# Attention with f on ScalarE and a scan clamped by its seed, routing constants on GpSimd, a shorter end of routing

### What is the reference?

```python
f = 1.0 / (1.0 + np.exp(-f_logit))            # B, H, S, D = 4, 8, 768, 48
for t in range(S):                            # gated linear attention
    state = f[:, :, t, :, None] * state + k[:, :, t] (outer) v[:, :, t]
    y[:, :, t] = q[:, :, t] @ state
x = y as [3072, 384]
# first MoE: 8 experts of 384 tokens each; (token, expert) pairs are taken in
# descending order of x @ w_gate until each token has an expert with room
out[mask_e] = np.maximum(x[mask_e] @ w1[e], 0) @ w2[e]       # F = 1024
h = out @ w_in                                               # F = 2048
result = (h * np.cos(h)) @ w_out
```

### What does the change do?

In attention, f moves from GpSimd to ScalarE. The backward scan takes the larger of product and seed instead of their sum, with the seed at the least value instead of zero, so the separate clamp goes; GpSimd copies the total from the scan for the minimum that is kept. Two instead of four products of the identity follow a chunk's other products, at another place. The last chunk's carried part of the outputs is issued after the scores. The constants of routing are made on GpSimd during attention instead of on VectorE after it. The end of routing computes in bfloat16 and in fewer steps. There are more identity products before the experts' first products, and the last two slots of the last expert are ordered by token tile.

```diff
-    FILL = 4
+    FILL = 2
-    WARM = 10
+    WARM = 16
+    WARM_TOKENS = 4
...
             for n in range(NT):
-                pool.wait_ge(tanh_done, n + 1)
-                if n >= 1:
-                    pool.wait_ge(b_done, n)
-                nc.gpsimd.tensor_scalar(f_tokens, zqk[:, n % SLOTS, 0], 0.5, 0.5, ALU.mult, ALU.add).then_inc(f_done, 1)
-                if n == SLOTS:
+                pool.wait_ge(after_done, n + 1)
+                if n % NC == 0 and n > 0:
+                    pool.wait_ge(lowest_done, n // NC + 1)
+                nc.gpsimd.tensor_copy(total[:, n % NC], after[:, :, 0]).then_inc(total_kept, 1)
+                if n == 3:
                     route_constants()
+                if n == 5:
+                    levels()
+                if n == 7:
+                    coarse_constants()
+                if n == 9:
+                    next_constants()
...
                 nc.scalar.activation(z, z, ACT.Tanh, scale=0.5).then_inc(tanh_done, 1)
+                n = bi * NC + c
+                if isinstance(n, int) and n == 0:
+                    act.wait_ge(scans_ready, 1)
+                else:
+                    act.wait_ge(b_done, n)
+                act.wait_ge(tanh_done, n + 1)
+                nc.scalar.activation(f_tokens, z, ACT.Copy, bias=0.5, scale=0.5).then_inc(f_done, 1)
...
-            nc.vector.memset(seed[:, :, 0:C], 0.0)
+            nc.vector.memset(seed[:, :, 0:C], LEAST)
...
                     dve.wait_ge(kt_done, n)
-                nc.vector.tensor_tensor_scan(flat(after)[:, ::-1], f[:, 1:][:, ::-1], seeds[:, ::-1], 0.0, ALU.mult, ALU.add).then_inc(after_done, 1)
+                    dve.wait_ge(total_kept, n)
+                nc.vector.tensor_tensor_scan(flat(after)[:, ::-1], f[:, 1:][:, ::-1], seeds[:, ::-1], 0.0, ALU.mult, ALU.max).then_inc(after_done, 1)
                 dve.wait_ge(after_done, n + 1)
-                nc.vector.tensor_scalar(total[:, c], after[:, :, 0], LEAST, None, ALU.max).then_inc(over_done, 1)
-                dve.wait_ge(over_done, 2 * n + 1)
-                nc.vector.reciprocal(over[:, :, 0], total[:, c]).then_inc(over_done, 1)
-                dve.wait_ge(over_done, 2 * n + 2)
+                nc.vector.reciprocal(over[:, :, 0], after[:, :, 0]).then_inc(over_done, 1)
+                dve.wait_ge(over_done, n + 1)
...
-                        nc.vector.tensor_tensor(sdec[:, 1 - s], state[:], total[:, c + 1, :, None].to_broadcast([P, NP, D]), ALU.mult).then_inc(sdec_done, 1)
+                        nc.vector.tensor_tensor(sdec[:, 1 - s], state[:], after[:, :, 0:1].to_broadcast([P, NP, D]), ALU.mult).then_inc(sdec_done, 1)
...
-                        route_constants()
...
-            next_constants()
             a_round(2, COARSE, 1, 1)
...
-            then(nc.vector.tensor_copy(pos_i[:], pos[:]))
-            nc.vector.tensor_single_scalar(hl_i[:, 0, :], pos_i[:], 7, ALU.logical_shift_right)
-            then(nc.vector.tensor_single_scalar(hl_i[:, 1, :], pos_i[:], P - 1, ALU.bitwise_and))
-            nc.vector.tensor_copy(hl[:], hl_i[:]).then_inc(hl_set, 1)
-            dve.wait_ge(hl_set, 1)
+            then(nc.vector.tensor_scalar(first_row[:], pos[:], (P - 1) / 2.0, P * ROUND, ALU.subtract, ALU.add))
+            nc.vector.scalar_tensor_tensor(lane[:], first_row[:], P * ROUND, pos[:], ALU.subtract, ALU.subtract).then_inc(lane_set, 1)
+            dve.wait_ge(lane_set, 1)
+            nc.vector.tensor_scalar(first_row[:], first_row[:], P * ROUND, None, ALU.subtract).then_inc(first_row_set, 1)
+            dve.wait_ge(first_row_set, 1)
...
-                nc.vector.tensor_tensor(ohl[:, tiles, :], irow[:, None, :].to_broadcast(shape), hl[:, 1, tiles, None].to_broadcast(shape), ALU.is_equal).then_inc(ohl_set, 1)
+                nc.vector.tensor_tensor(ohl[:, tiles, :], lanes[:, None, :].to_broadcast(shape), lane[:, tiles, None].to_broadcast(shape), ALU.is_equal).then_inc(ohl_set, 1)
             dve.wait_ge(idx_sum, 1)
-            then(nc.vector.tensor_copy(idxf[:], idx_ps[:, NT:2 * NT]))
-            then(nc.vector.scalar_tensor_tensor(idxf[:], idx_ps[:, 0:NT], float(P), idxf[:], ALU.mult, ALU.add))
-            nc.vector.tensor_copy(idx[:], idxf[:]).then_inc(idx_set, 1)
+            with nc.allow_low_precision("sums of a tile's first row and a lane are whole numbers under N"):
+                nc.vector.tensor_reduce(idx[:], idx_ps.rearrange("p (a i) -> p i a", a=2), AX.X, ALU.add).then_inc(idx_set, 1)
...
-                if keep_busy:
-                    for i in range(FILL):
-                        nc.tensor.matmul(pt[:, 0:P], ident[:], ident[:], start=True, stop=True)
...
                     if c < NC - 1:
                         pe.wait_ge(ks_done, bi * (NC - 1) + c + 1)
+                    if older:
+                        for i in range(FILL):
+                            nc.tensor.matmul(pt[:, 0:P], ident[:], ident[:], start=True, stop=True)
...
             for t in range(TT):
                 pe.wait_ge(gathered[t], 16)
+                if t > 0:
+                    for i in range(WARM_TOKENS):
+                        nc.tensor.matmul(acc[0][:, 0:P], ident[:], ident[:], start=True, stop=True)
...
+                    if last and j >= M2 - 2:
+                        if j == M2 - 1:
+                            slot(M1 + j - 1)
+                            tokens_out(j - 1, 0)
+                            tokens_out(j - 1, 1)
+                            slot(M1 + j)
+                            tokens_out(j, 0)
+                            tokens_out(j - 1, 2)
+                            tokens_out(j, 1)
+                            tokens_out(j, 2).then_inc(consumed, 2)
```

More of the change, by code:

```diff
@@ L141, in build @@
         partf = sb("partf", [P, 1], where=att)
-        lev_i = sb("lev_i", [P, 1], I32, where=att)
-        grp_i = sb("grp_i", [P, 1], I32, where=att)
         levf = sb("levf", [P, 1], where=att)
@@ L146, in build @@
         grow = sb("grow", [P, P], where=att)
-        irow = sb("irow", [P, P], where=att)
-        tile_no = sb("tile_no", [P, NT], where=att)
+        lanes = sb("lanes", [P, P], BF16, where=att)
+        tile_row = sb("tile_row", [P, NT], where=att)
         big = ExitStack()
@@ L211, in build @@
         pos = sb("pos", [P, NT], where=route)
-        pos_i = sb("pos_i", [P, NT], I32, where=route)
-        hl_i = sb("hl_i", [P, 2, NT], I32, where=route)
-        hl = sb("hl", [P, 2, NT], where=route)
+        lane = sb("lane", [P, NT], BF16, where=route)
+        first_row = sb("first_row", [P, NT], where=route)
         ohl = sb("ohl", [P, NT, P], BF16, where=route)
@@ L217, in build @@
         ohh = sb("ohh", [P, NT, 2, NT], BF16, where=route)
-        idxf = sb("idxf", [P, NT], where=route)
         route.close()
@@ L268, in build @@
         after_done = sem("after_done")
+        total_kept = sem("total_kept")
         over_done = sem("over_done")
@@ L327, in build @@
         vec_round = [sem("next_vec_step"), sem("fine_vec_step")]
-        next_consts = sem("next_consts")
+        levels_made = sem("levels_made")
+        levels_set = sem("levels_set")
         floored_set = sem("floored_set")
@@ L334, in build @@
         last_offset_done = sem("last_offset_done")
-        hl_set = sem("hl_set")
+        lane_set = sem("lane_set")
+        first_row_set = sem("first_row_set")
         ohh1_set = sem("ohh1_set")
@@ L510, in experts @@
             body(E - 1, False, True)
+        f_tokens = f[:, 1:1 + NP * (C + 1)].rearrange("p (j t) -> p j t", t=C + 1)[:, :, 0:C]
         block = ctx.enter_context(nc.Block())
@@ L523, in body @@
                         sp.wait_ge(f_done, n - SLOTS + 1)
-                    for a in range(2):
-                        sp.dma_start(zqk[DP * a:DP * a + rows, s, 0], chunk(n, a, rows)[:, 0]).then_inc(z_loaded[s], 16)
+                    if not first or c != 1:
+                        for a in range(2):
+                            sp.dma_start(zqk[DP * a:DP * a + rows, s, 0], chunk(n, a, rows)[:, 0]).then_inc(z_loaded[s], 16)
                     if not first or c >= SLOTS:
@@ L530, in body @@
                     if first and c == 0:
+                        for a in range(2):
+                            sp.dma_start(zqk[DP * a:DP * a + rows, 1, 0], chunk(1, a, rows)[:, 0]).then_inc(z_loaded[1], 16)
                         sp.wait_ge(pads_set, 1)
@@ L574, in route_constants @@
                 nc.gpsimd.iota(grow[:], pattern=[[1, E], [0, LEVELS]], base=0, channel_multiplier=0, allow_small_or_imprecise_dtypes=True)
-                nc.gpsimd.iota(irow[:], pattern=[[1, P]], base=0, channel_multiplier=0, allow_small_or_imprecise_dtypes=True)
                 nc.gpsimd.iota(lev_row[:], pattern=[[0, E], [1, LEVELS]], base=0, channel_multiplier=0, allow_small_or_imprecise_dtypes=True)
-                nc.gpsimd.iota(tile_no[:], pattern=[[1, NT]], base=0, channel_multiplier=0, allow_small_or_imprecise_dtypes=True)
```

(120 more changed lines are left out.)

### What does the profiler show before the change?

One profiled execution on the slowest core, in us unless ns is written; L12 is line 12 of the kernel. 1 busy time (PEld: TensorE's weight loads), 2 busy tenths in 40 slices (PEclk: granted clock), 3 DMA queues, 4 the chain that ended last, 5 costly groups with the idle time before them and its releaser, 6 DMA issues.

```text
span 876.4 us, 15638 instructions
## 1 busy us (share of the span) xinstructions
PE 812.8 (93%) x5704; PEld 786.5 (90%) x5704; DVE 514.0 (59%) x1088; ACT 448.0 (51%) x816; POOL 96.2 (11%) x116
## 2 busy tenths in 40 slices
PE   5999999667669999999999999999999999999995
PEld 4887878556569999999999999999999999999994
DVE  6999999677632662564266256436615633661662
ACT  2454545334452872593286258328626832862542
POOL 1211112000030002011100201100020120001001
PEclk9999999767779999999999999999999999999998
DMA  8986769950056171443417135341713524160000
GB/s 217 258 223 195 216 203 292 198 105 0 1 119 176 49 144 55 145 81 81 141 41 142 54 144 91 80 151 25 138 54 144 100 74 158 21 132 28 1 1 28
DMA packets 27799, 98.65 MB, mean 113 GB/s; under 512 B 4400, under 2 KB 7472, under 8 KB 25840
## 3 DMA queue, kind: packets, MB, share of 16 engines
q0 software_dynamic: 8480, 40.90, 22.2%
q1 hardware_dynamic: 12656, 46.75, 16.7%
q10 hardware_dynamic: 6624, 10.49, 4.4%
HBM read 88.68 MB, written 9.44 MB: 112 GB/s over the span
## 4 chain that ended last, share of the span: by engine, by line
PE 77%; DVE 15%; issue 4%; ACT 1%; POOL 1%; DMA 1%; DVEq 0%; SPq 0%; ACTq 0%; POOLq 0%
PE ps L1371 23%; PE ps L1372 23%; PE ps L1373 23%; DVE after L912 3%; PE ps L1296 2%; DVE kt L927 2%; DVE b L918 1%; DVE at L952 1%; DVE qt L926 1%; PE ps L1245 1%; PE ps L1217 1%; PE ps L1366 1%; PE ps L1211 1%; PE ps L1204 1%; PE ps L1223 1%
## 5 line engine op out<-in xcount | busy, mean ns | idle before, releaser
L1371 PE MATMUL ps<-m_hi,w_hi 128*128 128x384 f32 x384 | 130.8, 341 | 0.2 <-DVE m_lo L1166 0.2
L1373 PE MATMUL ps<-w_hi,h_lo 128*128 128x384 f32 x384 | 129.7, 338 | 0.0
L1372 PE MATMUL ps<-w_lo,h_hi 128*128 128x384 f32 x384 | 129.3, 337 | 0.0
L1372 PE MATMUL ps<-m_lo,w_hi 128*128 128x384 f32 x384 | 129.1, 336 | 0.0
L1373 PE MATMUL ps<-m_hi,w_lo 128*128 128x384 f32 x384 | 129.0, 336 | 0.0
L1371 PE MATMUL ps<-w_hi,h_hi 128*128 128x384 f32 x384 | 128.8, 335 | 0.0
L1153 DVE SCALAR_TENSOR_TENSOR h_lo<-ps,h_hi 128x384 fp32r<-128x384 f32 x64 | 35.7, 558 | 153.6 <-ACT h_hi L771 153.6
L771 ACT ACTIVATE h_hi<-ps 128x384 fp32r<-128x384 f32 x64 | 31.5, 492 | 147.1 <-PE ps L1373 147.1
L1173 DVE TENSOR_TENSOR h_lo<-turn,h_hi 128x384 fp32r<-128x384 f32 x128 | 70.9, 554 | 57.6 <-ACT h_hi L794 57.6
L804 ACT ACTIVATE turn<-ps,quarter 128x384 f32<-128x384 f32 x128 | 73.8, 577 | 46.2 <-PE ps L1373 46.2
L798 ACT ACTIVATE turn<-turn 128x384 f32<-128x384 f32 x128 | 67.5, 527 | 42.5 <-DVE turn L1183 42.5
(11 more groups left out here) (238 smaller groups left out, 1552.2 us busy)
## 6 DMA issues: line engine op xcount, KB each, us to landing
w_lo<-in_w_dram POOLq DMA_DIRECT2D x16, 1536.0 KB, 11.1
w_raw<-in_w_dram SPq DMA_DIRECT2D x14, 1536.0 KB, 7.0
zqk<-in_zqk_dram SPq DMA_DIRECT2D x42, 192.0 KB, 3.5
w_raw<-in_wfirst_dram SPq DMA_DIRECT2D x24, 256.0 KB, 4.0
w_lo<-in_wfirst_dram POOLq DMA_DIRECT2D x2, 3072.0 KB, 18.5
vin<-in_vpad_dram ACTq DMA_DIRECT2D x22, 256.0 KB, 4.1
x_rows<-y ACTq DMA_DIRECT2D x24, 192.0 KB, 3.4
zqk<-in_zqk_dram SPq DMA_DIRECT2D x42, 96.0 KB, 3.4
```

The source lines that it names most:

```text
L1371: nc.tensor.matmul(out, w[0], x[0], start=first, stop=False)
L1372: nc.tensor.matmul(out, w[0], x[1], start=False, stop=False)
L1373: return nc.tensor.matmul(out, w[1], x[0], start=False, stop=last)
```

### How long did it take before?

| | |
|---|---|
| median of 3 runs | 877.53 us (877.0 to 877.65) |
| profiled execution | 878.09 us, span 876.4 us |
| TensorE matmul busy | 812.8 us, 93% |
| VectorE busy | 514.0 us, 59% |
| ScalarE busy | 448.0 us, 51% |
| GpSimd busy | 96.2 us, 11% |
| chain that ended last | TensorE 77%, VectorE 15%, issue 4% |

### What was expected?

VectorE was taken to set attention's pace after the first batch, TensorE as next floor; savings of 10 + 4 + 2.5 + 1 + 1.8 + 0.5, about 20 us, gave 857.7 us, range 852 to 864 us.

### Did it help?

Faster: a run takes 1.7% less time than it did.

| | before | after |
|---|---|---|
| median | 877.36 us (877.0 to 877.65, 4 runs) | 861.72 us (861.26 to 863.64, 4 runs) |
| profiled execution, span | 876.4 us | 860.2 us |
| ratio to before | | 0.9826, 95% interval 0.9809 to 0.9843 |

A forecast was written before the change was run, and what follows sets the result against it.

The forecast's parts named there:

- The gain of a chunk: In attention, the clamp, kt and qt leave VectorE's queue 0.2 + 0.29 + 0.10, nearly 0.6 us a chunk.
- Attention: In attention, 16 chunks save 0.5 us each and the first five about 0.45 us each, roughly 10 us.
- TensorE as the next floor: In attention, TensorE's round, 6.3 us in the first batch, becomes the floor at 5.7 us with two identity products less.
- The first block of constants: After attention, VectorE's 5.0 us of constants go, but they hide the last chunk's output; 2.5 us counted.
- The second block: After attention, VectorE's second making of constants, 4.05 us, goes wholly as transposes are done by then; 4 us.
- Routing's end: At routing's end, index steps lose about 0.15 us, closing steps 0.4 us, one-hot compares perhaps 0.5 us; summed as 1 us.
- The three closing steps: At routing's end, the closing steps lose 0.4 us.
- The one-hot compares: At routing's end, the three compares, 3.42 us together, may gain a little as bfloat16, 0.5 us.
- Warming: Before the experts, more warming products save 1.8 us, as some eleven first matmuls run at half clock.
- The last slots: At the experts' end, the last scatter starts one product earlier, 0.5 us.
- The way to the slower side: In attention, ScalarE or GpSimd makes a chunk 0.9 us longer, kernel about 889 us; slower given 0.03.

### Why was the prediction right, and where its terms were off?

The forecast was 857.7 us with a range of 852 to 864 us; measured were 861.72 us. The direction and the size hold: 15.6 us of about 20. The terms do not all hold.

**The main cause** is VectorE's round in attention, which became shorter by 0.6 us a chunk in the loop (6.56 to 5.96 us), and 7.8 us of the 16.2 us in the spans are gained by the last backward scan. Most of it is f's place: with f alone moved to ScalarE in the old kernel, kt fell from 889 to 684 ns in the mean, the loop's period from 6.55 to 6.15 us, and the last scan began 5.2 us earlier, at 145.27 instead of 150.43 us. That kernel as a whole took 875.43 us, 0.9989 of before (0.9976 to 1.0002), no gain that can be told: a store of attention's rows landed late (17.0 us) and held back the last chunks' outputs. The changed kernel's store at the same place took 1.9 us. So f's 5.2 us are shown up to the last scan, and that they reach the end of the changed kernel is read from its lead, 7.8 us at that scan and 10.1 us at the last logits. The rest of the loop's gain, 0.18 us a chunk, has the size of the clamp's 0.18 us and 0.02 us of issue; that this is the clamp is argued from the periods, and no kernel with only the clamp taken out was run. The Trainium skill (GPSIMD Engine Reference, Key points) says that GpSimd shares its SBUF interfaces with VectorE, with contention in VectorE's instructions that have two SBUF inputs. By this rule kt and qt are the ones to suffer, and the trace agrees: kt took 1.09 us beside GpSimd's f and 0.69 us beside ScalarE's, and qt, beside f at the turns of the loop, 0.92 us instead of 0.68 us.

**The gain of a chunk, forecast as 0.2 us for the clamp, 0.29 us for kt and 0.10 us for qt.** The total of 0.6 us is what the loop shows, the two terms of the products are not. The forecast set mean lengths (0.89 and 0.70 us) against 0.60 us, which is the distance from qt's start to the next instruction's in the chain. Undisturbed, kt and qt are 0.68 us long. In the mean of all chunks kt lost 0.21 us and qt 0.02 us; in the usual chunk of the loop qt had nothing to lose (0.68 us before as well) and kt lost twice its mean. That the two errors cancelled is luck.

**Attention, forecast 10 us, measured 7.8 us.** The step that failed is the opening. I had every one of the first five chunks gain about 0.45 us. From the fourth scan to the last the gain was 8.9 us (126.2 to 117.4 us for 20 chunks, 5.87 us each, forecast 5.85), but the fourth scan itself began 1.1 us later, at 25.30 instead of 24.19 us. VectorE stood still for 3.87 us before the third scan, because chunk 2's gate logits landed late, with the DMA engines busy for 0.89 of the first 20 us (as before the change). An earlier load of chunk 1 let chunk 1 start 1.5 us sooner and was followed by a chunk 2 that came 1.3 us later; whether that load's new place is the reason wasn't tried, but in both traces with the new place the third scan began at 19.0 or 19.5 us, and in all four with the old place at 17.4 to 18.2 us.

**TensorE as the next floor, forecast at 6.3 us with four identity products and 5.7 us with two.** This step failed. With f on ScalarE and all four products left in, the loop ran at 6.15 us, and taking two away left it at 6.15 us, and the last batch at 5.99 us both times; only the first batch gained, 1.1 us from the fourth scan on, and a slower third chunk left 0.2 us of it. Two products less in the old kernel, with nothing else, measured 879.7 us, a ratio of 1.0036 (1.0012 to 1.0060), slower; its trace has a chunk of 8.42 us with TensorE at a granted clock of 0.50, after 1.83 us without work, and 0.4 us more of kt in two chunks where GpSimd's f now fell beside it. The forecast had the products down as cost alone. I had read a busy engine's period in one batch as its shortest one everywhere. Whether four products would hold up the 5.96 us of the changed loop is open.

**The first block of constants, forecast 2.5 us of its 5.0 us, measured 2.3 us.** The mechanism held: without it the chain runs through the last chunk's outputs, ScalarE's copies and the logits, done at 157.64 us. The size has a part that the forecast didn't name. Before, the last chunk's output was ready at 164.5 us, the constants ended 1.2 us later, and then VectorE stood for another 1.78 us around the load of a flag into a register, with nothing in the profile to wait for, before it took the last logits at 167.52 us. In the changed kernel that load falls into a wait for ScalarE. So 3.0 us went, and the way to the last output became 0.7 us longer (14.8 us from the last backward scan, against 14.1 us).

**The second block, forecast 4 us, measured 2.5 us.** The step "as the transposes are done by then" failed. Before, TensorE's 24 transposes hid behind the constants; now the chain shows them, 1.97 us for eight and 2.48 us for sixteen, at a granted clock of 0.64 from 164 to 169 us, and VectorE waits 1.45 us for the last.

**Constants on GpSimd during attention** cost little and not nothing. Their longest chain, from 61.56 to 71.96 us, held back GpSimd's copy of the total, and the next scan waited 0.46 us for it; the two periods there were 6.31 and 6.41 us, where the same two chunks of the loop's next pass took 5.96 and 6.20 us, so 0.6 us together, in the changed kernel and again in the one with the old warming products.

**The search, not in the forecast, gained 2.2 us** with its work unchanged. Its 210 products took 33.28 instead of 36.10 us, at a granted clock of 0.76 instead of 0.71. Three kernels with the old routing had 45.15, 47.10 and 45.73 us for the stretch against 46.93 us before. The length goes with the granted clock only roughly: 44.7 to 45.7 us at 0.76 to 0.78, 46.9 and 47.1 us at 0.71 and 0.73. That the clock is the reason is argued from TensorE's busy time and not shown. These 2.2 us filled up what other terms lacked, and the forecast total owes its nearness partly to them; that is luck.

**Routing's end, forecast 1 us, measured 0.4 us.** The three closing steps became one, as counted. The one-hot compares took 3.42 us in bfloat16 as in float32; the 0.5 us for them had no row behind it.

**Warming, forecast 1.8 us, measured 0.4 us in the two traces and nothing with the old products put back.** The gain I named is there: the first products run at 0.17 instead of 0.32 us, and 1.9 us come back. But I gave the products no price. They are in TensorE's queue ahead of the tokens' transposes, and the first x_hi came 1.5 us later for them. With the old ten and none between the transposes, the changed kernel took 861.75 us against 861.72 us.

**The last slots, forecast 0.5 us, measured 0.5 us.** The first tile's output is ready one product earlier, and GpSimd's three scatters, one every 1.27 us, all move with it.

**The way to the slower side** was ScalarE or GpSimd holding up a chunk. ScalarE took f's 0.63 us, and the scan waited for it only once in a pass of the loop, 0.3 us; GpSimd's share is the 0.6 us above.

### What carries over to other kernels?

An engine that is far from busy can still be costly: GpSimd was busy for 11% of the time, and its 0.6 to 1.2 us operation beside VectorE's two-input product made that one 0.4 us longer in four of the loop's six chunks, so look in the timeline for an instruction whose length varies at the same shape, and at who runs beside it. Before a block is counted as saved, list what else runs meanwhile and price it at the clock of that stretch; it becomes the next wait. Filler products that warm a clock are priced twice, by what they return and by how long the first real product waits behind them; here the two were equal. In attention the same kind of product was read as mere cost, and the kernel with two of four taken away was the slower one.

### What was not expected of the hardware?

- With f alone on ScalarE a 192 KB store took 17.03 us to land, issued 0.6 us after the first and 0.4 us before the second of GpSimd's two weight transfers of 1.5 MB, with the DMA engines busy for 0.96 of the 3 us before. In the changed kernel a store at the same place between them, behind engines busy for 0.31, took 1.9 us; in the old one a store 2.2 us ahead of them, behind engines busy for 0.98, took 5.6 us. The Trainium skill (DMA: Bandwidth & Descriptors, Issuing engines are not separate DMA queues) says that transfers of ScalarE, SyncE and GpSimd run on the same 16 DMA engines and interleave. By this rule a store of ScalarE can be late through other engines' transfers, and these three stores agree; which of the transfers in flight made it late is open.
- GpSimd's f became longer where it met VectorE's kt, as kt did: 0.96 to 1.16 us instead of 0.62 us.
- The same 210 products of routing's search took between 33.3 and 36.1 us, at mean granted clocks of 0.71 to 0.78, in kernels whose search has the same work.
- The scan costs the same with the larger-of as with the sum, 1228 ns, so here the clamp cost nothing in it.
